# Sparse attention and two expert layers: the order of TensorE's work over the last two tiles and the first expert

## The edit

- The last tile's output product is summed in the bank of the turned probabilities (`pt_ps`) and no longer in `blk[0]`; it waits for the copies out of that bank and not for the copy of the third value block.
- In slot 37 the first gate block of tile 8 is split: its high part, then the turn of tile 7's output, then its low part.
- In slot 36 the chunks of tile 7's output product stand ahead of the turns: chunks 3 to 5 before the first turn of the probabilities, then the turn of the hidden rows and chunk 6.
- For the first expert the first half of its columns is signalled by itself, ScalarE copies it on that signal, and the two products wait for the second halves only at the chunks that use them.

```diff
--- before.py
+++ after.py
@@ -200,6 +200,10 @@
         blk = [ps[:, 5, :], ps[:, 6, :]]
         tb = ps[:, 7, :]
+        def out_bank(t):
+            return blk[0] if t < NT - 1 else pt_ps
         names = (
@@ -569,7 +573,7 @@
...
                     if c % 4 == 0 or c == c0:
                         pe.wait_ge(s["t_free"], use[f"h{c // 4}", t] + 1)
-                    last = mm(blk[0], hid[:, c * P:(c + 1) * P], wo_s[:, c, :], start=(c == 0), stop=(c == CF - 1))
+                    last = mm(out_bank(t), hid[:, c * P:(c + 1) * P], wo_s[:, c, :], start=(c == 0), stop=(c == CF - 1))
                 if i == len(OUT) - 1:
                     last.then_inc(s["out_full"], 1)
@@ -603,6 +607,8 @@
...
                     last = mm(ps[:, c // 2, (c % 2) * MAIN:(c % 2 + 1) * MAIN], row_of(NT - 1)[:, c * P:(c + 1) * P], choice,
                               start=False, stop=(c % 2 == 1))
+                    if c == 1:
+                        last.then_inc(s["xt_half"], 1)
                 last.then_inc(s["xt_done"], 1)
             def count_experts():
@@ -676,7 +682,10 @@
...
                         if i == 0:
                             pe.wait_ge(s["wo_in"], 16)
-                            pe.wait_ge(s["val_copied"], t * 3 + 3)
+                            if t < NT - 1:
+                                pe.wait_ge(s["val_copied"], t * 3 + 3)
+                            else:
+                                pe.wait_ge(s["pt_copied"], 3 * NG)
                         ffn_out(t, i)
                 t = due(n, at, HID[2])
@@ -740,6 +749,10 @@
...
                         turn_probs(g, 0)
                         gate_low(t, 0)
+                    elif t > 0:
+                        gate_high(t, 0)
+                        turn_out(n)
+                        gate_low(t, 0)
                     else:
                         dense(n, BETA)
@@ -748,7 +761,8 @@
...
                         if t == 0:
                             first_block_end((wv_hi, wv_lo), 0, blk[0])
-                    turn_out(n)
+                    if probs:
+                        turn_out(n)
                     if probs:
                         turn_probs(g, 1)
@@ -771,8 +785,14 @@
...
                     if early:
                         first_block((wg_hi, wg_lo), early, blk[1])
+                    last_pair = due(n, BETA, HID[2]) if n == NG else None
+                    if last_pair is not None:
+                        ffn_out(last_pair, 1)
                     if probs:
                         turn_probs(g, 0)
+                    if last_pair is not None:
+                        turn_hidden(last_pair, 2)
+                        ffn_out(last_pair, 2)
                     if early:
                         first_block_end((wg_hi, wg_lo), early, blk[1])
@@ -790,7 +810,7 @@
...
                     if around is not None:
                         gate_high(around, 1)
-                    elif not early:
+                    elif not early and last_pair is None:
                         dense(n, BETA)
                     turn_out(n)
@@ -801,7 +821,7 @@
...
                         first_block_end((wv_hi, wv_lo), 1, blk[0])
                     t = due(n, GAMMA, OUT[2][0])
-                    if t is not None:
+                    if t is not None and last_pair is None:
                         ffn_out(t, 2)
                     turn_back_columns(n)
@@ -838,21 +858,26 @@
                 last.then_inc(s["xt_done"], 1)
             def hidden(e, par):
+                first = isinstance(e, int) and e == 0
                 pe.wait_ge(s["xt_act"], e + 2)
-                pe.wait_ge(s["xt_vec"], e + 2)
+                if not first:
+                    pe.wait_ge(s["xt_vec"], e + 2)
                 pe.wait_ge(w1_in[par], (e - par) * 8 + 16)
                 for n in range(C1 // 2):
...
                     for f in (2 * n, 2 * n + 1):
                         for c in range(CD):
+                            if first and f == 0 and c == 2:
+                                pe.wait_ge(s["xt_vec"], e + 2)
                             last = mm(ps[:, 2 + n % 2, (f % 2) * MAIN:(f % 2 + 1) * MAIN],
                                       w1_s[par][:, c, f * P:(f + 1) * P], xT[par][:, c, :], start=(c == 0), stop=(c == CD - 1))
                     last.then_inc(s["h_done"], 1)
             def outputs(e, par, ahead=True):
-                pe.wait_ge(s["h_act"], e * 2 + 3)
-                pe.wait_ge(s["h_vec"], e * 2 + 3)
+                first = isinstance(e, int) and e == 0
+                pe.wait_ge(s["h_act"], e * 2 + (2 if first else 3))
+                pe.wait_ge(s["h_vec"], e * 2 + (2 if first else 3))
                 pe.wait_ge(w2_in[par], (e - par) * 8 + 16)
                 for n in range(CD // 2):
@@ -860,6 +885,8 @@
...
                     for d in (2 * n, 2 * n + 1):
                         for f in range(C1):
+                            if first and d == 0 and f in (4, 6):
+                                pe.wait_ge(s["h_act"] if f == 4 else s["h_vec"], e * 2 + 3)
                             last = mm(ps[:, 4 + n, (d % 2) * MAIN:(d % 2 + 1) * MAIN],
                                       w2_s[par][:, f, d * P:(d + 1) * P], hT[:, f, :], start=(f == 0), stop=(f == C1 - 1))
@@ -1004,7 +1031,7 @@
...
                     if 0 < t < NT - 1:
                         act.wait_ge(s["dispatched"], t * 16)
-                    copy(row_of(t)[:, 0:DM], blk[0]).then_inc(s["out_copied"], 1)
+                    copy(row_of(t)[:, 0:DM], out_bank(t)).then_inc(s["out_copied"], 1)
             def out_turned(n):
                 t = due(n, BETA, X2)
@@ -1197,7 +1224,10 @@
             def slots(e, par):
-                act.wait_ge(s["xt_done"], e + 1)
+                if isinstance(e, int) and e == 0:
+                    act.wait_ge(s["xt_half"], 1)
+                else:
+                    act.wait_ge(s["xt_done"], e + 1)
                 copy(xT[par][:, 0:2, :], ps[:, 0, 0:2 * MAIN].rearrange("p (c n) -> p c n", c=2)).then_inc(s["xt_act"], 1)
             def expert(e, par, back, ahead, later=True):
```

More of the change, by code:

```diff
@@ L217, in build @@
             "first_spots chosen out_full out_copied picked ranked_set lneg_set spot_base lexp_set gate_step row_ready seen_set dispatched last_dispatched most_set "
-            "meta_in xs_in0 xs_in1 w1_a w1_b w2_a w2_b xt_done xt_act xt_vec h_done h_act h_vec "
+            "meta_in xs_in0 xs_in1 w1_a w1_b w2_a w2_b xt_half xt_done xt_act xt_vec h_done h_act h_vec "
             "yt_done yt_act yt_vec y_done y_act y_vec stored00 stored01 stored10 stored11 "
```

## What the kernel has to compute

```python
scores = scale * np.matmul(q, k.transpose(0, 1, 3, 2))
kth = np.partition(scores, -top_k, axis=-1)[..., -top_k:-top_k + 1]
mask = scores >= kth
...
return np.matmul(attn, v).astype(np.float32)

rms = np.sqrt(np.mean(x * x, axis=-1, keepdims=True) + 1e-06)
xn = x / rms * rms_g
g = xn @ w_gate
silu = g * (1.0 / (1.0 + np.exp(-g)))
val = xn @ w_val
return (silu * val @ w_out).astype(np.float32)

logits = x @ w_gate
expert_idx = np.argmax(logits, axis=1)
...
h = np.maximum(np.einsum('ecd,edf->ecf', disp, w1), 0.0)
y = np.einsum('ecf,efd->ecd', h, w2)
for i in range(N):
    if keep[i]:
        out[i] = gate_w[i] * y[expert_idx[i], pos[i]]
```

## The kernel as it stood

| | before |
|---|---|
| time, median of 3 runs (lowest to highest) | 643.31 us (643.21 to 644.11) |
| time of the profiled execution | 643.73 us |
| its span in the profile | 641.9 us |
| TensorE matmul busy | 614.3 us (96%) |
| VectorE busy | 411.7 us (64%) |
| ScalarE busy | 327.2 us (51%) |
| GpSimd busy | 265.5 us (41%) |
| chain of waits that ended last, by engine | PE 86%, DVE 7%, ACT 2%, issue 2% |

### Its profile

One profiled execution on the slowest core, in us unless ns is written; L12 is line 12 of the kernel. 1 busy time (PEld: TensorE's weight loads), 2 busy tenths in 40 slices (PEclk: granted clock), 3 DMA queues, 4 the chain that ended last, 5 costly groups with the idle time before them and its releaser, 6 DMA issues.

```text
span 641.9 us, 11148 instructions
## 1 busy us (share of the span) xinstructions
PE 614.3 (96%) x3935; PEld 471.6 (73%) x3935; DVE 411.7 (64%) x912; ACT 327.2 (51%) x713; POOL 265.5 (41%) x375
## 2 busy tenths in 40 slices
PE   7799889999999999999999999999999999999994
PEld 5456665775766766766766766757579999999994
DVE  3999999898898998997997997902011111011110
ACT  4777876866766766766756757643111111111100
POOL 1876875464365464563554654542310110111101
PEclk9999999999999999999999999999999999999998
DMA  9899800000000000000000000000595776766501
GB/s 237 211 356 349 231 17 0 11 25 2 17 18 1 18 18 1 18 18 2 18 17 2 2 18 2 1 17 1 195 386 179 277 257 216 279 209 242 174 2 39
DMA packets 55182, 65.45 MB, mean 102 GB/s; under 512 B 32282, under 2 KB 32282, under 8 KB 55132
## 3 DMA queue, kind: packets, MB, share of 16 engines
q1 hardware_dynamic: 53388, 60.05, 29.1%
q0 software_dynamic: 1744, 4.76, 2.0%
HBM read 52.89 MB, written 12.30 MB: 102 GB/s over the span
## 4 chain that ended last, share of the span: by engine, by line
PE 86%; DVE 7%; ACT 2%; issue 2%; POOL 1%; POOLq 0%; ACTq 0%; DVEq 0%
PE ps L572 14%; PE ps L863 11%; PE ps L849 11%; PE ps L526 7%; PE ps L532 7%; PE ps L527 7%; PE ps L507 6%; PE ps L480 6%; PE ps L465 4%; PE ps L491 4%; DVE w_top L1362 2%; DVE m L1356 2%; PE ps L700 1%; DVE w_top L1349 1%; PE ps L874 1%
## 5 line engine op out<-in xcount | busy, mean ns | idle before, releaser
L1553 POOL TENSOR_TENSOR s_ring<-s_ring,z_pair 128x576 f32<-128x576 f32 x72 | 100.8, 1422 | 62.3 <-ACT z_pair L1057 62.3
L1362 DVE MATCH_REPLACE8 w_top<-m,w_top 128x576 f32<-128x576 f32 x144 | 106.2, 748 | 0.0
L1356 DVE MAX8 m<-w_top 128x8 f32<-128x576 f32 x144 | 102.0, 752 | 0.0
L572 PE MATMUL ps<-wo_space,hid 128*128 128x512 f32 x216 | 100.7, 593 | 0.8 <-issue 0.8
L526 PE MATMUL ps<-w_parts,x_hi 128*128 128x512 f32 x196 | 81.7, 417 | 0.0
L527 PE MATMUL ps<-w_parts,x_hi 128*128 128x512 f32 x196 | 77.4, 395 | 0.0
L863 PE MATMUL ps<-arena,w_loads 128*128 128x168 f32 x512 | 75.8, 307 | 0.6 <-issue 0.6
L1576 POOL DMA_INDIRECT out_rows<-arena,s_ring x16 | 15.1, 941 | 147.0 <-DVE arena L1386 144.5
L849 PE MATMUL ps<-arena,w_loads 128*128 128x168 f32 x512 | 74.3, 306 | 0.6 <-ACT arena L922 0.6
L849 PEld LDWEIGHTS ps<-arena,w_loads 128*128 128x128 f32 x512 | 73.3, 190 | 0.9 <-ACT arena L922 0.9
L863 PEld LDWEIGHTS ps<-arena,w_loads 128*128 128x128 f32 x512 | 73.2, 190 | 0.8 <-issue 0.8
(11 more groups left out here) (143 smaller groups left out, 883.9 us busy)
## 6 DMA issues: line engine op xcount, KB each, us to landing
w_loads<-in_moe_w SPq DMA_DIRECT2D x16, 2048.0 KB, 8.9
dispatched_rows<-drow SPq DMA_DIRECT2D x18, 260.0 KB, 5.9
w_loads<-in_moe_w_gate SPq DMA_DIRECT2D x3, 1024.0 KB, 7.6
w_loads<-in_moe_w_val SPq DMA_DIRECT2D x3, 1024.0 KB, 9.8
wo_space<-in_moe_w_out SPq DMA_DIRECT2D x1, 3072.0 KB, 12.8
arena<-dispatched_rows SPq DMA_DIRECT2D x8, 341.2 KB
out_rows<-drow SPq DMA_DIRECT2D x9, 256.0 KB, 4.2
q_space<-in_q SPq DMA_DIRECT2D x8, 256.0 KB, 3.4
```

What stands on the lines that cost most here:

```text
L572: last = mm(blk[0], hid[:, c * P:(c + 1) * P], wo_s[:, c, :], start=(c == 0), stop=(c == CF - 1))
L1356: vec.max(m8[:, 2 * (n % 2) + a, i, :], w_top[:, a, :]).then_inc(s["top_step"], 1)
L1362: vec.match_replace(w_top[:, a, :], m8[:, 2 * (n % 2) + a, i, :], w_top[:, a, :], NEG).then_inc(s["top_step"], 1)
L1553: gp.tensor_tensor(row, row, z_pair[:, a, :], ALU.subtract).then_inc(s["lowered"], 1)
```

## A guess before measuring

TensorE was taken to bound the kernel wherever the change acts; the filled waits summed to 2.6 us, and with a little taken off for semaphore latencies the forecast was 640.9 us, range 640.2 to 641.9.

## Timing with the edit

The kernel needs nearly the same time, 0.45% less.

| | before | after |
|---|---|---|
| time, median of 5 runs each (lowest to highest) | 643.31 us (642.52 to 644.11) | 640.28 us (639.78 to 641.34) |
| ratio, 95% interval | | 0.9955 (0.9942 to 0.9968) |
| time of the profiled execution | 643.73 us | 639.78 us |
| its span | 641.9 us | 638.0 us |
| TensorE matmul busy | 614.3 us | 613.1 us |

The median fell by 3.03 us (643.31 less 640.28); by the interval of the ratio the gain lies between 2.1 and 3.7 us. The forecast was 640.9 us, 2.4 us less.

The account below looks back on a forecast made before the run.

Parts of the forecast that it names:

- TensorE bounds the kernel here, and the gain is passed on to the end.: From last attention pair to first expert's end TensorE idles briefly; behind it experts fill 19.00 of 19 us, so gain lasts.
- Slot 36, output chunks ahead of the turned probabilities: Slot 36: chunk 3 ahead of turning the probabilities fills the wait for ScalarE's exponential, nothing new waits: 0.28 us.
- Slot 37, the turn of tile 7's output between the high and the low part of the next gate block: Slot 37: four low-part matmuls behind the turn cover the logits' 0.78 us wait for the turned output's copy: 0.75 us.
- The last tile's output in the other bank: Last tile's output product: in the other bank it need not wait for the value copy: 0.39 us.
- The first expert's hidden product: First expert: ScalarE's half copy starts early, two chunks run during VectorE's copy; of 0.65 us idle, 0.55 us saved.
- The first expert's output product: First expert: output product starts on the first four hidden chunks while the last is copied: 0.6 of 0.64 us.
- I take off a little for semaphore latencies.: Whole sum: a little is taken off the 2.6 us for semaphore latencies, giving 640.9 us.
- The way to the other side: Waits inside matmul runs stop early weight loads, slot 37's turn delays the tanh; with lower granted clock, 643.9 us.

## Looking back

### Why the prediction was right in its direction and short in its size

The forecast was a gain of 2.4 us (640.9 us, 640.2 to 641.9), each wait priced by at most the idle time that the profile puts in brackets before the waiting row; measured were 3.03 us (640.28 us, at the fast edge of that range; 2.1 to 3.7 us by the interval). The timed runs alone leave room for 2.4 us; the traces do not. The main cause of the gain is that TensorE, which is busy nearly without a break here, had five waits for copies and an exponential of other engines filled with its own work or made shorter: the stretch from the start of tile 7's output product to the start of the second expert's rows fell from 68.84 to 65.59 us, by 3.25 us, and nothing behind it took it back (152.9 us before and after).

- **TensorE bounds the kernel here, and the gain is passed on to the end.** Right. In the expert loop TensorE is busy 19.00 of 19 us in both traces.
- **Slot 36, output chunks ahead of the turned probabilities: 0.28 us, and nothing new waits.** The old wait was filled, and with that part alone the stretch was 0.34 us shorter; but that this is near 0.28 us is in part luck, as two misses nearly cancel. The old wait cost some 0.50 us: the turn behind it started 3.02 us after the six matmuls ahead of it (420.17 to 423.19), where a turn follows six such matmuls after 2.58 us with no wait (423.69 to 426.27), and the turn itself took 0.50 us to the next start, against 0.44. And something new does wait: the fifth chunk needs ScalarE's copy of the hidden rows, which ended at 422.93 us, and the twelve matmuls took 5.32 us instead of 5.15, 0.17 us given back. The forecast saw no room for this, but it had no margin: eight matmuls of 0.43 us from 420.17 us are through at 423.61 us, and the copy ended at 423.63 us. The later turn of the probabilities did no harm: ScalarE's copies of them end at 427.94 us, and TensorE uses them from 430.08 us.
- **Slot 37, the turn of tile 7's output between the high and the low part of the next gate block: 0.75 us.** Right in mechanism, 0.92 us with that part alone. The low part of 0.94 us covers ScalarE's copy of the turned rows (0.60 us), and the logits start with no wait.
- **The last tile's output in the other bank: 0.39 us.** The step whose size was furthest off: 0.63 us with that part alone. The mechanism, a wait made needless, is shown by a kernel with the other bank and the old wait: its stretch took 68.85 us, against 68.84 before.
- **The first expert's hidden product: 0.55 us.** Right in mechanism and near in size. Measured 0.59 us in the whole change: it starts 0.67 us sooner (1.32 us behind the start of the matmuls that select the last tile's rows, 1.99 before), and 0.08 us comes back inside it (9.28 us up to the small counting matmul behind it, 9.20 before), where its third chunk waits for VectorE's copy: that copy ends at 471.69 us, and the chunk's weights are loaded from 471.75 us.
- **The first expert's output product: 0.6 us.** Right in mechanism. Measured 0.78 us with the split waits of this product alone, 0.77 us in the whole change: it started 0.81 us after the counting matmul before, and 0.03 us after it now.
- **"I take off a little for semaphore latencies."** The wrong step, together with the prices from the brackets. The terms of the sum were 2.57 us, the measured savings 3.25 us; what was taken off should have been added. The bracket counts from the modelled end of the row ahead to the next start. A row of four transposes is drawn as 0.60 us long, while the next row starts 0.43 us after it when nothing waits. So a wait of 0.39 us in brackets moved the next start by 0.56 us, and the matmuls behind it took 0.07 us longer as well. The trace of before already had the comparison: elsewhere in it the same two pieces follow each other after 0.44 us, here after 0.99 us.
- **The way to the other side: half waits inside the runs of matmuls, a late tanh, a lower granted clock.** It came only in small part. The wait inside the hidden product gave back 0.08 us and the new wait inside slot 36's twelve matmuls 0.17 us; the splits in the output product gave back nothing that shows (0.78 us saved for a wait of 0.81 us from start to start). The tanh was no wait (from 440 to 455 us TensorE was busy 15.00 of 15 us), and the granted clock was 1.00 in every stage that was read between 417 and 552 us, in both traces.

The Trainium skill says of TensorE, in "Perfetto Trace Analysis", section "Tensor Engine Instruction (MATMUL, LD_WEIGHTS)", that the profiler computes the end of its instructions from their size and does not observe it. The traces here are in line with it: the start behind an unhindered row of 0.60 us lies 0.17 us before that row's end. They do not tell a modelled end that comes late from matmuls that truly overlap; for the price of a wait it makes no difference.

The profiled executions of before and after differ by 3.9 us (spans of 641.9 and 638.0), more than the stretch: 0.69 us of it lies ahead of all that was changed and belongs to the executions. The starts of tile 7's output product lay at 419.28, 419.40, 419.40, 419.50, 419.52 and 420.29 us in the six other kernels, with the part that a kernel held making no pattern in it.

### What to carry to other kernels

Where one engine works without a break, price a wait from the start of one piece to the start of the next, and compare it with a place where the same two pieces follow each other unhindered; the idle in brackets was the lower bound here. To cover a copy that the next matmul needs, put independent work of at least the copy's length between the two, or split the wait so that the first chunks need only the half that is ready. Then look at where the next copy is needed: here a wait moved into a row of matmuls, where no bracket shows it, and gave back 0.17 us. Compare short stretches between two landmarks of the traces: this told 0.34 us apart, where 10 timed runs could not.

### What the runs showed of the hardware

The start of the kernel differed between the eight profiled executions by up to 1.5 us, with the same instructions. The first score product is eight matmuls. Timelines of before and of after, TensorE and the first VectorE row behind it:

```profile
8.44 2.29 PE L480 MATMUL ps<-arena,q_cols 64*128 64x288 f32 x8 [0.35 <-ACT q_cols L958]
...
11.46 1.42 DVE L1343 MAX8 m<-s_ring 128x8 f32<-128x576 f32 x2 [4.12 <-ACT s_ring L922]
```

```profile
8.60 1.24 PE L484 MATMUL ps<-arena,q_cols 64*128 64x288 f32 x8 [0.35 <-ACT q_cols L985]
...
10.57 1.42 DVE L1373 MAX8 m<-s_ring 128x8 f32<-128x576 f32 x2 [3.22 <-ACT s_ring L949]
```

The same eight matmuls took 2.29 us in one of these executions and 1.24 us in the other, and VectorE, which is busy 10.00 of 10 us from 20 to 30 us in both, began at 11.46 and 10.57 us. With the other bank alone they took 1.24 us as well, and VectorE began at 10.01 us, as an earlier row was quick there too: four transposes from 5.56 us on took 0.69 us, and 1.06 us in before and in after. The two executions of the eight that had the 2.29 us (before, and slot 36 alone) are those whose output product of tile 7 starts latest, at 420.17 and 420.29 us, though only part of the difference is left by then. The granted clock reads 1.00 from 8 to 11 us in both before and after, yet the factor of 1.85 is near what the clock's two levels of 1.2 and 2.4 GHz would give. That the level rose earlier in one execution than in the other is argued from this, not shown, and why it would is open. The granted clock does differ later: from 20 to 30 us, where VectorE and not TensorE is full, it reads 0.96 in the two executions with the 2.29 us and 0.77 to 0.81 in the six others.
